# ELU through two ScalarE functions and a GpSimd multiply-and-add, and another order of chunk pairs in two product phases

### What does this kernel compute?

```python
# q, k, v: 4 x 8 x 576 x 64; scores are masked where block_i < block_j (blocks of 64)
attn = softmax(q @ k.T / 8 with the mask);  x = attn @ v      # regrouped to 2304 x 512
g = x @ w_gate                    # 512 x 1536
x = (g * sigmoid(g) * (x @ w_val)) @ w_out
h = x @ w_in                      # 512 x 2048
g = where(h > 0, h, exp(minimum(h, 0)) - 1)
return g @ w_out2                 # 2304 x 512, float32
```

### What does the change do?

The ELU's exponential becomes `relu(-h)` followed by `exp(-that)`, both on ScalarE, which is exp(min(h, 0)); GpSimd then multiplies by 1 and adds -1 in place of its minimum and add, and VectorE's last step stays. ScalarE takes the next group's P1 copy ahead of its last exponential, and VectorE takes the sum C12 ahead of the second ELU step. In the gate phase the first two tile pairs take turns on each chunk pair; in the ELU phase both go over the first two chunk pairs before either takes the third. So the third chunk pair is needed later and the second tile pair's weights sooner; the preparation of both moves accordingly. One addition of the last attention pair goes from VectorE to GpSimd.

```diff
 
             return 5 * g + SUMS.index(what) + 1
 
+
+
+        SEQ = [(p, c) for p in range(2) for c in range(NC - 1)] + [(p, NC - 1) for p in range(2)]
+        SEQ1 = [(p, c) for c in range(NC) for p in range(2)] + [(p, c) for p in range(2, NP1) for c in range(NC)]
+        SEQ3 = SEQ + [(p, c) for p in range(2, NP2) for c in range(NC)]
+
         def group(g):
 
             if g < G1:
-                return 2 * (g // (2 * NC)) + g % 2, (g // 2) % NC
-            return NM1 + (g - G1) // NC, (g - G1) % NC
+                p, c = SEQ1[g // 2]
+                return 2 * p + g % 2, c
+            p, c = SEQ3[g - G1]
+            return NM1 + p, c
 
         def last_group(m):
 
-            return m // 2 * 2 * NC + 2 * (NC - 1) + m % 2 if m < NM1 else G1 + (m - NM1) * NC + NC - 1
+            return max(g for g in range(G1 + G3) if group(g)[0] == m)
 
         def bank(g, i):
...
                 sp.dma_start(step_slot(early_f, u_f, s)[:, :, :], src).then_inc(landed, 16)
 
             for e in range(NE):
-                p, c = divmod(e, NC)
-                if c == 0 and p < NP1 - 1:
-                    if p == 0:
-                        sp.wait_ge(pv_done, HEADS)
+                p, c = SEQ1[e]
+                if e == 0:
+                    sp.wait_ge(pv_done, HEADS)
+                    load_a(2)
+                    load_a(3)
+                if e == 2 * NC - 1:
+                    load_a(4)
+                    load_a(5)
+                if 2 <= p < NP1 - 1 and c == 0:
                     load_a(2 * p + 2)
                     load_a(2 * p + 3)
                 if e == NE - NC:
...
                     normalize(n - 1)
             denominators(PAIRS - 1, 1)
             widen(PAIRS - 1)
-
-            for i in range(4):
-                b_add(2, i)
+            fold(PAIRS - 1, 0)
 
             def times(e, at, out_of, i):
...
                                  wo_unit(wo_hi0, wo_hi1, f).bitcast(FP32), ALU.subtract).then_inc(wo_lo_done, 1)
 
             for e in range(NE):
-                p, c = divmod(e, NC)
+                p, c = SEQ1[e]
+                if e == 0:
+                    for i in range(8):
+                        a_add(2 + i // 4, i % 4)
+                if e == 1:
+                    for i in range(4):
+                        b_add(2, i)
+                if e == 2 * NC - 1:
+                    for i in range(4):
+                        a_add(4, i)
                 for i, (what, sig) in enumerate((("C22", 1), ("C21", 3), ("C12", 4))):
                     gp.wait_ge(sig_done, 4 * e + sig)
                     times(e, WHERE[what], what, 0)
+                if e == 2 * NC - 1:
+                    for i in range(4):
+                        a_add(5, i)
                 for i, what in enumerate(("C22", "C21", "C12")):
                     gp.wait_ge(mul_done, 6 * e + i + 1)
                     times(e, WHERE[what], what, 1)
-                if c < 2 and p < NP1 - 1:
+                if 2 <= p < NP1 - 1 and c < 2:
                     for i in range(4):
                         a_add(2 * p + 2 + c, i)
                 if p == NP1 - 1:
...
             for f in range(WO_0, NF1):
                 wo_to_lo(f)
 
-            for bi in range(NC, 2 * NC):
-                if bi == 2 * NC - 1:
-                    for i in range(8):
-                        a_add(NM1 + i // 4, i % 4)
+            for bi in range(NC, 2 * NC - 1):
                 for i in range(4):
                     b_add(bi, i)
+            for i in range(8):
+                a_add(NM1 + i // 4, i % 4)
 
             def w2_to_lo(f):
                 gp.wait_ge(w2_hi_done, f + 1)
...
                                  ALU.subtract).then_inc(w2_lo_done, 1)
 
             for g3 in range(G3):
-                p, c = divmod(g3, NC)
+                p, c = SEQ3[g3]
                 for i, (f, h) in enumerate(((1, 1), (0, 0), (1, 0), (0, 1))):
+                    if g3 == 0:
+                        b_add(2 * NC - 1, i)
                     gp.wait_ge(e_done, 4 * g3 + i + 1)
                     tile = mid[g3 % 2][:, f, h, :]
-                    gp.tensor_scalar(tile, tile, 1.0, -1.0, ALU.min, ALU.add).then_inc(em_done, 1)
+                    gp.tensor_scalar(tile, tile, 1.0, -1.0, ALU.mult, ALU.add).then_inc(em_done, 1)
                 if c == 0 and p < NP2 - 2:
                     for i in range(4):
                         a_add(NM1 + p + 2, i)
...
                 act.activation(B_hi[bi % NC][:, slot, :, :], B_f[bi % NC][:, slot, :, :], ACT.Copy)\
                     .then_inc(b_hi_done, 1)
 
-            def outer(fn, e, g, i):
+            def outer(fn, e, g, i, scale=1.0):
 
                 what, src, f, h = (("C22", sum_x, 1, 1), ("C11", None, 0, 0), ("C21", sum_c, 1, 0),
                                    ("C12", sum_u, 0, 1))[i]
...
                 else:
                     act.wait_ge(sums_done, sums_by(g, what))
                 tile = bank(g, 0) if src is None else src[g % 2][:, :]
-                return act.activation(mid[e % 2][:, f, h, :], tile, fn)
+                return act.activation(mid[e % 2][:, f, h, :], tile, fn, scale=scale)
 
             def wo_to_hi(f):
                 part, units = (0, WO_0) if f < WO_0 else (1, WO_1 - WO_0) if f < WO_1 else (2, NF1 - WO_1)
...
 
 
             for e in range(NE):
-                p, c = divmod(e, NC)
+                p, c = SEQ1[e]
                 p1_to_sb(2 * e)
                 at_least(act, mid_out[e % 2], 16 * (e // 2))
+                if e == 1:
+                    b_to_hi(1, 0)
+                    b_to_hi(1, 1)
                 for i in range(4):
+                    if i == 3:
+                        p1_to_sb(2 * e + 1)
                     outer(ACT.Sigmoid, e, 2 * e, i).then_inc(sig_done, 1)
-                    if e < NC - 1:
-                        b_to_hi(e + 1, i)
-                p1_to_sb(2 * e + 1)
-                if e < NC - 1:
-                    for i in range(4, 7):
-                        b_to_hi(e + 1, i)
-                if c > 0 and p < NP1 - 1:
+                    if e == 1:
+                        b_to_hi(1, i + 2)
+                    elif e == 2:
+                        b_to_hi(2, i)
+                    elif e == 3 and i > 0:
+                        b_to_hi(2, i + 3)
+                if e == 0:
+                    for i in range(4):
+                        a_to_hi(2 + i // 2, i % 2)
+                elif e == 1:
+                    b_to_hi(1, 6)
+                elif e == 2 * NC - 1:
+                    for i in range(4):
+                        a_to_hi(4 + i // 2, i % 2)
+                elif 2 <= p < NP1 - 1 and c > 0:
                     for i in range(2):
                         a_to_hi(2 * p + 1 + c, i)
                 if p == NP1 - 1:
...
                 act.wait_ge(w2_in_done[f >= W2_0], 16 * (NF2 - W2_0 if f >= W2_0 else W2_0))
                 act.activation(w2_unit_hi(f), w2_f[:, f, :], ACT.Copy).then_inc(w2_hi_done, 1)
 
+            def below(g3, i):
+
+                outer(ACT.Relu, g3, G1 + g3, i, scale=-1.0).then_inc(below_done, 1)
+
+            def exp_below(g3, i):
+
+                act.wait_ge(below_done, 4 * g3 + i + 1)
+                f, h = ((1, 1), (0, 0), (1, 0), (0, 1))[i]
+                tile = mid[g3 % 2][:, f, h, :]
+                act.activation(tile, tile, ACT.Exp, scale=-1.0).then_inc(e_done, 1)
+
             def g_to_hi(s):
                 act.wait_ge(g_in[s % NS], 16 * (s // NS + 1))
                 act.activation(g_hi[s % NS][:, :, :], g_f[s % NS][:, :, :], ACT.Copy).then_inc(g_hi_done, 1)
 
             for g3 in range(G3):
-                p, c = divmod(g3, NC)
-                p1_to_sb(G1 + g3)
+                p, c = SEQ3[g3]
+                if g3 == 0:
+                    p1_to_sb(G1)
                 act.wait_ge(mid_out[g3 % 2], 16 * (NE // 2 + g3 // 2))
-                for i in range(4):
-                    outer(ACT.Exp, g3, G1 + g3, i).then_inc(e_done, 1)
-                    if g3 == 0:
-                        b_to_hi(2 * NC - 1, i)
-                if g3 == 0:
-                    for i in range(4, 7):
-                        b_to_hi(2 * NC - 1, i)
+                below(g3, 0)
+                below(g3, 1)
+                exp_below(g3, 0)
+                below(g3, 2)
+                exp_below(g3, 1)
+                below(g3, 3)
+                exp_below(g3, 2)
+                if g3 < G3 - 1:
+                    p1_to_sb(G1 + g3 + 1)
+                exp_below(g3, 3)
+                if g3 < 3:
+                    for slot in range(*((0, 2), (2, 5), (5, 7))[g3]):
+                        b_to_hi(2 * NC - 1, slot)
                 if c == 1 and p < NP2 - 2:
                     for i in range(2):
                         a_to_hi(NM1 + p + 2, i)
...
                 last.then_inc(x_done, 1)
 
             for e in range(NE):
-                p, c = divmod(e, NC)
+                p, c = SEQ1[e]
                 for i in range(2):
```

(56 more changed lines are left out.)

### What does the profiler show before the change?

How to read it: one execution, slowest core, us unless ns; L and a number is a source line. 1 busy time by engine, 2 the same in 40 slices (tenths; PEclk the granted TensorE clock), 3 DMA queues, 4 the chain that set the end, 5 groups by cost and what they waited for, 6 DMA issues and landing times.

```text
span 1144.3 us, 16996 instructions
## 1 busy us (share of the span) xinstructions
PE 1057.4 (92%) x6074; PEld 982.8 (86%) x6074; DVE 644.2 (56%) x1108; ACT 483.4 (42%) x1079; POOL 577.6 (50%) x542
## 2 busy tenths in 40 slices
PE   8999999997899999999999995878778879999998
PEld 7888888877899999999999995877777778888886
DVE  7999989967756556554242435555555543222221
ACT  7999989963322322333242333223322234222221
POOL 2886599857655655657020227666666677000000
PEclk9999999998999999999999997999999989999999
DMA  6555545520212212135233330222322353444433
GB/s 159 130 127 125 120 108 125 125 54 29 65 55 93 81 68 92 56 120 198 83 85 96 97 91 34 101 89 87 102 101 83 137 203 111 125 125 124 120 101 97
DMA packets 161475, 117.88 MB, mean 103 GB/s; under 512 B 100784, under 2 KB 142768, under 8 KB 161392
## 3 DMA queue, kind: packets, MB, share of 16 engines
q1 hardware_dynamic: 161392, 116.80, 35.2%
HBM read 74.45 MB, written 37.75 MB: 98 GB/s over the span
## 4 chain that ended last, share of the span: by engine, by line
PE 68%; POOL 13%; DVE 8%; issue 5%; ACT 4%; DMA 1%; SPq 1%; ACTq 0%; DVEq 0%; POOLq 0%
PE ps_m L996 25%; PE ps_m L1065 17%; PE ps_m L1035 10%; POOL mid L810 8%; PE ps_o L932 4%; PE ps_w L891 3%; POOL B_f L680 3%; PE ps_s L873 3%; PE ps_s L879 3%; DVE sum_u L1403 2%; DVE sum_x L1403 2%; ACT mid L1189 2%; DVE A_lo L1408 1%; PE ps_w L843 1%; DVE B_lo L1414 1%
## 5 line engine op out<-in xcount | busy, mean ns | idle before, releaser
L996 PE MATMUL ps_m<-B_hi,A_hi 128*128 128x384 f32 x840 | 295.5, 352 | 70.7 <-DVE sum_x L1403 39.4
L996 PE MATMUL ps_m<-B_hi,A_lo 128*128 128x384 f32 x840 | 290.8, 346 | 0.0
L996 PE MATMUL ps_m<-B_lo,A_hi 128*128 128x384 f32 x840 | 290.1, 345 | 0.0
L996 PEld LDWEIGHTS ps_m<-B_hi,A_hi 128*128 128x128 f32 x840 | 164.7, 196 | 83.4 <-DVE sum_x L1403 47.7
L810 POOL TENSOR_SCALAR mid<-mid 128x384 f32<-128x384 f32 x96 | 146.9, 1547 | 79.4 <-ACT mid L1189 79.4
L996 PEld LDWEIGHTS ps_m<-B_hi,A_lo 128*128 128x128 f32 x840 | 165.3, 197 | 0.0
L996 PEld LDWEIGHTS ps_m<-B_lo,A_hi 128*128 128x128 f32 x840 | 165.3, 197 | 0.0
L1496 DVE TENSOR_TENSOR g_lo<-g_f,g_hi 128x768 fp32r<-128x768 f32 x48 | 46.7, 977 | 117.9 <-ACT g_hi L1252 117.9
L1065 PE MATMUL ps_m<-w_hi,g_lo 128*128 128x512 f32 x288 | 112.1, 389 | 0.0
L1065 PE MATMUL ps_m<-w_lo,g_hi 128*128 128x512 f32 x288 | 112.0, 389 | 0.0
L1065 PE MATMUL ps_m<-w_hi,g_hi 128*128 128x512 f32 x288 | 112.0, 389 | 0.0
(11 more groups left out here) (112 smaller groups left out, 2194.4 us busy)
## 6 DMA issues: line engine op xcount, KB each, us to landing
g_mid<-mid SPq DMA_DIRECT2D x24, 768.0 KB, 3.4
g_f<-g_mid SPq DMA_DIRECT2D x48, 384.0 KB, 3.2
u_mid<-mid SPq DMA_DIRECT2D x18, 768.0 KB, 3.4
u_f<-u_mid SPq DMA_DIRECT2D x33, 384.0 KB, 3.2
k_nat<-in_k SPq DMA_DIRECT2D x64, 128.0 KB, 2.7
q_nat<-in_q SPq DMA_DIRECT2D x64, 128.0 KB, 2.7
out<-y_sb SPq DMA_DIRECT2D x18, 256.0 KB, 3.9
o_sum<-o_both SPq DMA_DIRECT2D x31, 144.0 KB, 2.3
```

The costliest lines, as they stand in the source:

```text
L996: last = pe.matmul(bank(g, at), x[j][:, a, k, :], y[c][:, b, k, :], start=(opens and i == 0), stop=closes, skip_group_check=not opens)
```

### What were the times without the change?

| what | value |
|---|---|
| median of 3 runs (lowest, highest) | 1146.05 us (1145.96, 1147.24) |
| the profiled execution: time, span | 1146.07 us, 1144.3 us |
| busy: TensorE, VectorE, ScalarE, GpSimd | 1057.4, 644.2, 483.4, 577.6 us |
| GpSimd's ELU step (L810), 96 instructions | 146.9 us busy, 1.547 us each |
| VectorE's sums (L1403, 120 of sum_u) | 0.553 us each |
| TensorE's idle time behind the sum sum_x (L1403) | 39.4 us |

### What happened to the run time?

New time over old: 0.9712, so faster.

The kernel after takes 1113.3 us (median of 4 runs, 1112.14 to 1115.91) against 1146.64 us: a ratio of 0.9712, 95% interval 0.9694 to 0.9731, or 33 us less. The prediction was 1111 us (1096 to 1126).

A forecast was written before the change was run, and what follows sets the result against it. A loop through VectorE, ScalarE and GpSimd was taken to bound the ELU phase. Gains of 30 us from 24 shorter groups and 5 us from the chunk pairs' order gave 1146 - 35 = 1111 us, range 1096 to 1126.

The forecast's parts named there:

- two wrong sizes: ELU phase: 30 us gain from shorter loops over 24 groups; both product phases: 5 us net from the chunk pairs' new order.
- The pace in the ELU phase: ELU phase: a loop through VectorE, ScalarE and GpSimd sets the pace, 10.44 us a group; TensorE's own need is 7.2 us.
- GpSimd's step falls to 0.55 us: ELU loop: as a multiply-and-add, GpSimd's step takes 0.55 us, taken from 0.46 us for one of 320 columns.
- The new loop is 8.3 us: ELU phase, one C22 to the next: 8.3 us a group, 9.35 with a weight split, in place of 10.44.
- The first ELU step: VectorE's step on the ELU loop, between GpSimd's first step and C12, put at 0.85 us.
- The second ScalarE function: ELU loop: a new step of about 0.5 us ahead of each exponential; the full 58 us isn't reached.
- C12 ahead of the second ELU step: ELU loop: the sum places C12, 0.55 us, right after the first ELU step; no separate gain was given.
- The new order of chunk pairs brings 5 us: Start of both product phases: 5 us net gain, mostly in the ELU phase.
- the third chunk pair's preparation: Start of both product phases: it leaves the path, while the second tile pair's weights come onto it; 5 us net.
- If ScalarE reloaded its function table: ELU phase, way to a slower kernel: six or so reloads a group at 1 us, about 1230 us; slower had chance 0.03.

### Why was the prediction right?

It forecast 35 us less, and 33 less were measured. The mechanism was right for the ELU; that the sum came so close is in part luck, because two wrong sizes nearly cancelled. The main cause of the gain is GpSimd's step: an instruction that multiplies and adds takes 0.58 us where the one with the minimum took 1.55, and two of them, then one more, lay on the loop that sets the pace of the ELU phase. With the minimum alone put back the changed kernel took 1174.95 us in place of 1113.3, more than the kernel before (1146.64; the ratio is 1.0244).

- *The pace in the ELU phase is a loop through VectorE, ScalarE and GpSimd, 10.44 us a group, not TensorE.* Right. After the change it is 8.99 us with a weight split, and loops that are 1.46 us shorter are where the time went: from the first sum C22 of the phase to the last it is 251.0 us before and 218.5 after, 32.5 of the 33 us. The first three loops have no part in that (42.4 us before, 42.3 after), because the new order of chunk pairs takes there what the ELU gains (38.5 with the ELU part alone).
- *GpSimd's step falls to 0.55 us.* Right: mean 0.577, single ones 0.51 to 0.82. It was read off another multiply-and-add of this kernel, of nearly the same size, and not off the instruction that was to be replaced.
- *The new loop is 8.3 us, and 9.35 with a weight split.* Close: 7.98 to 8.50, and 8.99. The first ELU step was put at 0.85 us, as long as it was before; on the chain it holds up the sum C12 by 0.48 us. That 0.37 us is the mis-sized term of this sum: with a weight split the other terms are each within 0.15 us of what was measured. In the groups at 8.50 us the last ELU step also takes 1.08 us instead of 0.56, beside the weight sums of GpSimd.
- *The second ScalarE function is paid on the same loop, so TensorE's pace isn't reached.* Right, and it is a large price: with the minimum merely left out (positive inputs then give wrong values) the kernel took 1089.06 us, and TensorE was busy in the whole of the middle of the phase. With the relu, and the early P1 copy and C12, but the chunk pairs in the same old order, it took 1111.51 us, 22 us more. What the relu costs by itself no run shows; since the early C12 shortens the loop, it should be more than that.
- *C12 ahead of the second ELU step shortens the loop.* It was in the sum only by the order of its terms. It is the second condition of the gain: with it put back alone the kernel took 1140.52 us, 25 us more than the kernel after by the ratios.
- *The new order of chunk pairs brings 5 us.* Wrong, and this is the step that failed. The order alone made the kernel before slower, 1150.25 us, a ratio of 1.0032 (1.0019 to 1.0045), and the ELU part alone took 1111.51 us, so it brings 36 us and not 30. The prediction let the third chunk pair's preparation leave the path, against the weights of the second tile pair. It didn't leave it: GpSimd's four activation sums for that pair, 1.8 us each, stay in the first group and now stand one ahead of each ELU step, so that GpSimd first idles for 2.9 us and then has three of them between its steps. From the first C22 to the last ELU step of that group it is 14.4 us with the order alone changed and 11.5 before. VectorE's splits of the same pair come in three portions instead of one, but on the loop all the same, and cost 8.4 us in place of 7.8. The two make up 3.6 us of the 3.7 that were lost.
  The portions also stop TensorE three times, and its granted clock falls to 0.50 in or behind the stops. In the kernel after that makes the sum C12 0.6 to 0.8 us later in two groups (one with the ELU part alone), and with the order alone it costs nothing.
  In the gate phase no effect of the new order can be seen: the first sum X1 of the ELU phase starts at 687.11 us before and 687.14 after, and between 685.9 and 691.0 us in the other runs, the old order's and the new one's mixed. The two errors, 6 us too little for the ELU and 8 too much for the order, nearly cancelled.
- *If ScalarE reloaded its function table between relu and exponential, six times a group at 1 us, the kernel would take about 1230 us.* The sum doesn't give that: six times 24 us on top of 1111 is 1255. There was also a price in the trace before, 1.28 us for each of its three table loads. But nothing was reloaded there: in the trace after there are three table loads of 1.28 us in the whole span (0.75, 253.08 and 689.75 us), as many as before, and none inside the loop. The Trainium skill's page "ScalarE: Activation LUTs", section "Table sets: the hidden batching unit", says that cheap functions, relu among them, are in every table set. By that no reload is needed between relu and exponential, and this trace agrees.

One more gain was in no term. The last of the loops fell from 12.44 to 7.98 us. Before, ScalarE's P1 copy for the last group stands behind four copies of output weights that wait for their DMA, and starts at 937.27 us, 2.1 us behind the landing; now it is taken ahead of them. With the P1 copy alone put back this loop took 12.20 us, but most of the others were 0.2 us shorter, so that the kernel took 1115.67 us, about the same.

What makes the minimum dear inside GpSimd stays open, since the runs only exchange it. That the places of GpSimd's activation sums and VectorE's splits make up the loss by the new order is read from the traces; no run puts either back alone.

### What carries over to other kernels?

Where a round through three engines sets the pace, an instruction on it is worth its length in every group, and a second cheap one that makes the slow one unnecessary can pay; price both from the kernel's own rows of the same operation and size. The order of the instructions on the loop is worth as much as their speed: here the place of one sum was 25 us. Putting a piece of preparation between the steps of such a loop isn't hiding it: here four sums that ran in a row while GpSimd had nothing else to do cost 2.9 us more once each stood ahead of a step. Where matmuls run at the lower clock behind a pause, look at what the next sum waits for before counting them.

### What did the runs show of the hardware that was not expected?

- GpSimd's `tensor_scalar` on 128x384 float32 in place took 1.547 us in the mean with (min, add) and 0.519 with (mult, add), with nothing else in the kernel changed: the operation makes a factor of three. With (min, add) back in the changed kernel the mean was 1.513 us, against 0.577. Single ones took up to 1.80 us with the one and up to 0.82 with the other.
- After a pause of 7.5 us TensorE's matmuls started 0.32 us apart instead of 0.17: in the kernel after from 705.53 to 707.77 us at a granted clock of 0.50 (1.2 GHz), and 0.17 apart again from 708.06 on, at 1.00 (2.4 GHz). 12 of them then need 3.7 to 4.2 us in place of 2.1. Whether that costs anything depends on what else the next sum waits for: 0.6 to 0.8 us a group in the kernel after; nothing with the minimum put back (loops of 11.59 us with the slow matmuls and 11.73 without) and nothing with the old ELU in the new order (4.73 and 4.72 us from C22 to C12 with either).
- VectorE's first ELU step, which reads two tiles of SBUF, took 0.85 us in 22 of 24 groups before, where the next step of GpSimd ran through all of it, and 0.55 or 0.56 us in 22 of 24 after, where it ran beside less than half of it or not at all. With the multiply alone it took 0.85 us in 13 of 24, so a step of GpSimd beside it is enough, and it needn't be the minimum. The second ELU step, which reads one of its tiles from PSUM, took 0.56 us before although a step of GpSimd ran beside it in 22 of 24.
